# Low weight parts of two y phases made by GpSimd, unit by unit, in place of VectorE

**Profiler page.** The page is one execution under the profiler, slowest core; times in us unless marked ns, Lnnn a source line. Parts: engine busy times, 40 slices in busy tenths (PEclk is TensorE's granted clock), DMA queues, the critical chain, the costliest instruction groups (busy, mean ns, idle before and its releaser), DMA issues.

```text
span 1135.7 us, 18037 instructions
## 1 busy us (share of the span) xinstructions
PE 1049.3 (92%) x5760; PEld 854.3 (75%) x5760; DVE 812.2 (72%) x1177; ACT 700.0 (62%) x1246; POOL 533.4 (47%) x566
## 2 busy tenths in 40 slices
PE   6675879997998999998999999999899999999998
PEld 5565757885667888887888878876678888788886
DVE  6567616776974767955768948779858889488693
ACT  3344535656645667855659657777467787577763
POOL 5667638871076880167940555500745402565100
PEclk9888869998999999998999999999999999999999
DMA  9879635668646678746687543366543586433662
GB/s 303 243 214 286 219 116 166 202 196 282 192 145 209 188 232 274 226 137 199 193 273 245 161 148 97 95 217 191 153 148 98 157 257 191 152 93 111 192 213 88
DMA packets 180204, 213.04 MB, mean 188 GB/s; under 512 B 18064, under 2 KB 157328, under 8 KB 180112
## 3 DMA queue, kind: packets, MB, share of 16 engines
q1 hardware_dynamic: 180112, 211.89, 60.1%
HBM read 165.68 MB, written 46.14 MB: 187 GB/s over the span
## 4 chain that ended last, share of the span: by engine, by line
PE 70%; DMA 8%; DVE 7%; POOL 7%; ACT 3%; issue 3%; SPq 1%; ACTq 0%; DVEq 0%
PE ps L553 23%; PE ps L554 22%; PE ps L555 22%; DMA wraw<-in_w 4%; POOL wr L749 3%; DMA quarter<-in_w 3%; DVE hl L1094 2%; PE ps L523 2%; PE ps L535 1%; DVE wr L1014 1%; POOL prob L728 1%; DMA wraw<-w_scr 1%; ACT wr L823 1%; PE ps L548 1%; POOL prob L722 1%
## 5 line engine op out<-in xcount | busy, mean ns | idle before, releaser
L749 POOL TENSOR_TENSOR wr<-wraw,wr 128x256 fp32r<-128x256 f32 x384 | 354.3, 955 | 461.7 <-ACT wr L823 460.8
L553 PE MATMUL ps<-xs,wr 128*128 128x512 f32 x672 | 268.2, 399 | 24.3 <-ACT s L844 10.9
L553 PE MATMUL ps<-hl,wr 128*128 128x512 f32 x672 | 266.8, 397 | 11.5 <-DVE hl L1094 10.2
L1094 DVE TENSOR_TENSOR hl<-s,hl 128x512 fp32r<-128x512 f32 x336 | 230.5, 701 | 62.0 <-ACT hl L895 61.0
L554 PE MATMUL ps<-xs,wr 128*128 128x512 f32 x672 | 266.0, 396 | 0.0
L555 PE MATMUL ps<-xs,wr 128*128 128x512 f32 x672 | 265.5, 395 | 0.0
L823 ACT CAST wr<-wraw 128x512 fp32r<-128x512 f32 (+1 forms) x356 | 208.1, 595 | 91.1 <-DMA wraw<-w_scr 50.0
L554 PE MATMUL ps<-hl,wr 128*128 128x512 f32 x672 | 263.6, 392 | 0.0
L555 PE MATMUL ps<-hl,wr 128*128 128x512 f32 x672 | 263.4, 392 | 0.0
L895 ACT CAST hl<-s 128x512 fp32r<-128x512 f32 x336 | 201.5, 620 | 53.1 <-PE ps L555 51.6
L553 PEld LDWEIGHTS ps<-xs,wr 128*128 128x128 f32 x672 | 128.6, 191 | 60.0 <-POOL wr L749 17.5
(11 more groups left out here) (54 smaller groups left out, 1122.7 us busy)
## 6 DMA issues: line engine op xcount, KB each, us to landing
wraw<-w_scr SPq DMA_DIRECT2D x384, 128.0 KB, 3.0
wraw<-in_w SPq DMA_DIRECT2D x288, 128.0 KB, 2.4
wr<-l_scr SPq DMA_DIRECT2D x192, 128.0 KB, 3.3
quarter<-in_w SPq DMA_DIRECT2D x32, 512.0 KB, 5.0
w_scr<-wsum SPq DMA_DIRECT2D x32, 512.0 KB, 3.4
qk_sb<-in_qk SPq DMA_DIRECT2D x24, 640.0 KB, 8.8
l_scr<-wr SPq DMA_DIRECT2D x96, 128.0 KB, 2.3
v_sb<-in_v SPq DMA_DIRECT2D x24, 384.0 KB, 7.1
```

Of the source, the lines that this page charges most:

```text
L553: pe.matmul(ps, w_hi, x_hi_, start=first, stop=False, skip_group_check=True)
L749: pool.tensor_tensor(wr[:, n % WR, LO, :], wraw[:, n % WR, LO, :], wr[:, n % WR, HI, :].bitcast(F32), ALU.subtract).then_inc(w_lo, 1)
L1094: dve.tensor_tensor(hl[:, m % HR, LO, :], src[:, :], hl[:, m % HR, HI, :].bitcast(F32), ALU.subtract).then_inc(g_lo, 1)
```

**Starting point.**

| what | value |
|---|---|
| time, median of three runs | 1133.1 us (1132.65 to 1133.53) |
| the profiled execution: its own time, its span | 1137.58 us, 1135.7 us |
| PE busy | 1049.3 us (92%) |
| DVE busy | 812.2 us (72%) |
| ACT busy | 700.0 us (62%) |
| POOL busy | 533.4 us (47%) |
| DMA moved | 213.04 MB, 188 GB/s |

**Task.**

```python
x = attention(q, k, v, mem_k, mem_v)      # 3072 x 512
h = x @ moe_w_in                          # 512 -> 2048
x = (h - np.tanh(h)) @ moe_w_out          # 2048 -> 512
h = x @ moe2_w_in
g = np.maximum(h, 0.0) + alpha * np.minimum(h, 0.0)
out = g @ moe2_w_out
```

**Patch.** The 48 y units of blocks 0 and 3 that DVE made in pairs are made by POOL, one unit in each subtraction, in the loop in which it makes the others; it runs up to eight units ahead of the unit in whose turn it stands, as far as the high parts are there. The store and TensorE wait for POOL's semaphore. One set of sums of weight quarters moves from POOL's turn at (2, 4) to (2, 3) in block 0.

```diff
-POOL_LOW, DVE_LOW, STORED = 0, 1, 2
+MADE_LOW, KEPT_LOW, STORED = 0, 1, 2
@@ store_low
-                sp.wait_ge(v_lo, HIGH_DVE[n])
+                sp.wait_ge(kept_lo, low_count(n))
@@ weights_in, TensorE
-                elif low_by(n) == DVE_LOW:
-                    pe.wait_ge(v_lo, HIGH_DVE[n])
+                elif low_by(n) == KEPT_LOW:
+                    pe.wait_ge(kept_lo, low_count(n))
@@ weights_low, GpSimd
-                for n in [n for n in range(n0, min(n1, len(MADE))) if low_by(n) == POOL_LOW]:
+                for n in [n for n in range(n0, min(n1, len(MADE))) if low_by(n) != STORED]:
                     pool.wait_ge(w_hi, HIGH_AT[n] + 1)
                     pool.tensor_tensor(wr[:, n % WR, LO, :], wraw[:, n % WR, LO, :], wr[:, n % WR, HI, :].bitcast(F32),
-                                       ALU.subtract).then_inc(w_lo, 1)
+                                       ALU.subtract).then_inc(w_lo if low_by(n) == MADE_LOW else kept_lo, 1)
@@ GpSimd's loop
-                        if b == 0 and (i, p) in ((1, 7), (2, 4)):
+                        if b == 0 and (i, p) in ((1, 7), (2, 3)):
                             job_sums(job_at(b, PB - 1) + Y_ORDER.index(i) + 1)
@@ VectorE
-            def weights_low(n1):
-
-                while lows[0] < len(HIGHS) and HIGHS[lows[0]][0] < n1:
-                    group = HIGHS[lows[0]]
-                    lows[0] += 1
-                    if low_by(group[0]) == DVE_LOW:
-                        dve.wait_ge(w_hi, lows[0])
-                        at = slice(group[0] % WR, group[0] % WR + len(group))
-                        dve.tensor_tensor(wr[:, at, LO, :], wraw[:, at, LO, :], wr[:, at, HI, :].bitcast(F32),
-                                          ALU.subtract).then_inc(v_lo, 1)
@@ VectorE's y phase
                         t3_sum(b, p)
-                        weights_low(MADE["y", b, PB - 1, 1] + 3)
                         t2_sum(b, p)
                 for i in Y_ORDER[1:]:
                     for p in range(PB):
                         low(b, p, i)
-                        weights_low(MADE["y", b, p, i] + 3)
```

More of the change, by code:

```diff
@@ L142 @@
 UNIT_AT = list(MADE)
-POOL_LOW, DVE_LOW, STORED = 0, 1, 2
+MADE_LOW, KEPT_LOW, STORED = 0, 1, 2
 def low_by(n):
     kind, b, _, i = UNIT_AT[n]
-    return POOL_LOW if kind == "h" or i == 1 else DVE_LOW if b % NB == 0 else STORED
+    return MADE_LOW if kind == "h" or i == 1 else KEPT_LOW if b % NB == 0 else STORED
 def low_count(n):
@@ L175 @@
 HIGH_AT = {_n: at for at, group in enumerate(HIGHS) for _n in group}
[L176 to L180, removed]
 def y_unit(b, p, i):
@@ L320, in build @@
         w_lo = sem("w_lo")
-        v_lo = sem("v_lo")
+        kept_lo = sem("kept_lo")
         lo_in = [sem(f"lo_in{s}") for s in range(WR)]
@@ L385, in load_w @@
                     sp.wait_ge(made, n - WR + 1)
-                    if low_by(n - WR) == DVE_LOW:
+                    if low_by(n - WR) == KEPT_LOW:
                         sp.wait_ge(lo_stored[n % WR], 16 * slot_count(n - WR))
@@ L402, in load_w @@
                     sp.dma_start(wraw[:, n % WR, LO, :], src).then_inc(w_in[n % WR], 16)
-                if n >= 8 and low_by(n - 8) == DVE_LOW:
+                if n >= 8 and low_by(n - 8) == KEPT_LOW:
                     store_low(n - 8)
@@ L558, in weights_in @@
                 n = MADE[kind, b, p, i] - 1
-                if low_by(n) == POOL_LOW:
+                if low_by(n) == MADE_LOW:
                     pe.wait_ge(w_lo, low_count(n))
-                elif low_by(n) == DVE_LOW:
-                    pe.wait_ge(v_lo, HIGH_DVE[n])
+                elif low_by(n) == KEPT_LOW:
+                    pe.wait_ge(kept_lo, low_count(n))
                 else:
@@ L1002, in inverse_sum @@
                 dve.reciprocal(prcp[:, u % PR, :], rows[:, u % PR, :]).then_inc(rcp_ready, 1)
-            lows = [0]
-            def weights_low(n1):
-                while lows[0] < len(HIGHS) and HIGHS[lows[0]][0] < n1:
-                    group = HIGHS[lows[0]]
-                    lows[0] += 1
-                    if low_by(group[0]) == DVE_LOW:
-                        dve.wait_ge(w_hi, lows[0])
-                        at = slice(group[0] % WR, group[0] % WR + len(group))
-                        dve.tensor_tensor(wr[:, at, LO, :], wraw[:, at, LO, :], wr[:, at, HI, :].bitcast(F32),
-                                          ALU.subtract).then_inc(v_lo, 1)
             def add11(b, p):
```

**Effect.** Change in run time: +2.1%.

The changed kernel takes 1158.42 us (median of four runs, 1155.26 to 1159.9) against 1133.32 us before: the ratio is 1.0212, with a 95% interval of 1.0183 to 1.0241, so it is slower by about 25 us.

The account below looks back on a forecast made before the run. VectorE sets the pace in two y phases and GpSimd's subtractions add to it: per phase 14 us leave, 35 come, 5 pass beneath and 6 find room, +10; two give +20, less 2: 1151 us, between 1128 and 1180 us.

Parts of the forecast that it names:

- The two engines must be added up, not overlapped: Y phases of blocks 0 and 3: GpSimd hardly advances while VectorE subtracts SBUF to SBUF, so their times add.
- one GpSimd subtraction stood 5.18 us: Kernel before, block 0's y phase: with VectorE busy all the time, one subtraction holds GpSimd 5.18 us, unfinished at 320 us.
- GpSimd gets on at a tenth of its speed, and TensorE would wait for GpSimd: Y phases: GpSimd runs at about a tenth of its speed while VectorE subtracts SBUF to SBUF; TensorE then waits for GpSimd.
- the eight subtractions in 21.4 us: Kernel before, end of the y phase: GpSimd's eight subtractions for the next block take 21.40 us, 2.7 us each.
- 20 us net for two phases, less 2: Blocks 0 and 3: +10 us per phase gives +20; 2 us off, as GpSimd is no longer held to VectorE's place.
- 14 us of gain: Each y phase: VectorE, which sets the pace, loses 24 pairs at 0.6 us, about 14 us.
- 24 us of price: Each y phase: 48 GpSimd subtractions at 0.72 us, 35 us, less 5 beneath VectorE and about 6 finding room early.
- 5 that pass beneath VectorE: Each y phase: about 5 us of GpSimd's 35 us pass beneath VectorE, leaving +16 us if the sum bound the phase.
- 6 that find room: Each y phase: the first pass's low parts find room before VectorE fills up, about 6 us, reducing +16 to +10 us.
- the 0.72 us for each subtraction: Y phases: one single-unit GpSimd subtraction costs 0.72 us where VectorE leaves room; 48 make 35 us per phase.
- The two phases are alike: The y phases of blocks 0 and 3 are each charged +10 us, together +20 us.
- The strongest way to the other side, 1118 us: Y phases: GpSimd's subtractions slip into VectorE's gaps, freeing TensorE, 5 to 10 us per phase back; chance of faster 0.14.

**Why the prediction came out right, and where its reasons did not.**

The kernel became slower by about 25 us, 1133.3 to 1158.4 us; 1151 us was forecast, with a range of 1128 to 1180 us. The main cause is sharing: GpSimd's subtractions hold up VectorE's. With zeros written by GpSimd in place of the 96 subtractions, everything else as changed, the kernel took 1122.2 us, 36 us less. A second cause, which the forecast missed, gives about half of the net loss: two sets of sums of weight quarters, which GpSimd makes, SyncE stores in DRAM and loads again as weight units, came late. With only these put ahead of the low parts the kernel took 1146.5 us, 12 us less.

**The two engines must be added up, not overlapped: right.** It was read from a row in which one GpSimd subtraction stood 5.18 us in a window where VectorE was full. In the changed kernel VectorE's 512-wide subtractions took 1.1 to 1.2 us while GpSimd subtracted, and 0.68 us where it had a pause. With zeros, which GpSimd writes without reading, they stayed at 0.69 us. The section "SBUF: two separate sides" of the Trainium skill's page "SBUF — State Buffer" states that a VectorE operation with two SBUF inputs and a GpSimd operation that reads SBUF exclude each other for a whole instruction, whoever comes first. The trace agrees, 1.22 against 0.69 us, and so does the run with zeros.

**GpSimd gets on at a tenth of its speed, and TensorE would wait for GpSimd: wrong.** The rows of before showed GpSimd starved by a VectorE that never paused; but the eight subtractions in 21.4 us, read as 2.7 us each, were one of 16.1 us and seven of 0.7 to 1.2 us. In the changed kernel they take turns: GpSimd makes a low part in 1.1 us, and VectorE pays. By the rows of its matmuls TensorE waited 23.3 us for VectorE's tiles from 240 to 345 us and not for GpSimd; where VectorE was full, the matmuls started 0.15 us behind the end of VectorE's tile, and GpSimd's low part had been ready 8.7 us or more before. About 16 us of the 23.3 are three long waits in which VectorE was itself waiting (see the term that was missing). Whoever adds up two engines' work still has to ask which of them loses the turn: here the one on the critical path.

**The size of the sharing, 20 us net for two phases, less 2: too large.** With the two sets of sums put ahead, which leaves sharing alone, the kernel stood at 1146.5 us, 12.5 us over the kernel before beside it (1134.0 us). With the sums ahead and zeros it stood at 1114.1 us. So taking the work from VectorE is worth 20 us (1134.0 to 1114.1), and sharing costs 32.5 us, which contains all that a subtraction costs over a zero. Per phase the forecast set 14 us of gain against 24 us of price (35, less 5 that pass beneath VectorE and 6 that find room); in the profiles it was 13.1 against 14.5 us in block 3 and 13.6 against 18.9 us in block 0. By the profiles the gain was well sized (by the medians it is 10 us a phase), and the price was 5 to 10 us a phase too large. The term that was mis-sized is the 0.72 us for each subtraction. VectorE was busy 18 us longer although 52 operations, about 29 us of its work (44 at 0.6 us, eight half-size ones at 0.33), had left it; spread over the 96 subtractions that is about 0.5 us each, and 48 x 0.5 = 24 us a phase, less the 11 us that the forecast let pass, is 13 us: an estimate, as the 11 us weren't measured by themselves. (The pairs were 26 operations a phase, not 24, which leaves the 14 us as they are.)

**The two phases are alike: wrong.** The change made in block 3 alone cost 1.9 us, 1.0027 of the time before, with an interval of 1.0002 to 1.0052. Block 3 up to the end of its first y product got 3.6 to 4.5 us shorter in every kernel in which VectorE doesn't make its low parts, and with the change the rest got longer by 5.8 us. Block 0, whose phase also holds the late sums, got 16.2 us longer.

**The term that was missing: 12 us of order.** The diff moved one set of sums from one turn of GpSimd's loop to the turn before it, and the forecast put nothing on it. What counts is not the turn: before, GpSimd had no low parts to make in that part of the loop and came to the sums as soon as their quarters had landed. Now eight more low parts stand ahead of the first set and twelve ahead of the second, and they wait for high parts that ScalarE makes at TensorE's pace. Measured from the block's first matmul the sets came 2.8 and 12.9 us later; the store of each and the loads behind it in SyncE's program came late too. TensorE stood still for 4.3 us instead of 0.6 behind the first set and for 7.0 us instead of not at all behind the second; a wait of 4.6 us between them was there before (5.25 us). Part of the price is clock: in the two 20 us windows of the stalls the granted clock was 0.75 and 0.74, against 0.83 and 1.00 in the same windows of the kernel before, and after the wait that ended at 276.04 us the matmuls stand 0.43 us apart for 4 us, on the chain, which is the lower level (1.2 GHz); late in the phase they stand 0.23 us apart.

So the time came within 8 us of the forecast partly by luck, through two errors of opposite sign: sharing 6 us too dear (18 against 12.5), and an order worth 12 us not seen.

**The strongest way to the other side, 1118 us, if GpSimd's work slips into VectorE's gaps: fell.** It is near what the kernel takes when neither cost is there, with zeros in place of the subtractions and the sums ahead: 1114.1 us.

**What to carry to other kernels.**

Before work goes from VectorE to GpSimd, see what both operations read: if VectorE subtracts from SBUF to SBUF at that place, each GpSimd operation that reads SBUF may lengthen a VectorE operation by most of its own time (here about 0.5 of 0.72 us), and an engine that gets rid of work can end up busier (812 to 830 us with 52 instructions fewer). And look at everything else that stands in the receiving engine's program: work that came at once on an idle engine now stands behind waits, so put what feeds a long chain (sum, store, load, copy) ahead of what has slack. A test that keeps the waits and signals but takes away the reads, and another that mends the order alone, tell the two apart.

**What the runs showed of the hardware.**

Who gets the turn isn't fixed. In the kernel before, one GpSimd subtraction stood from 314.82 us for 16.1 us while VectorE's operations of 128x512 followed one another at 0.6 us without a stretch, and ended only when VectorE came to additions with an operand in PSUM (from 330.26 us):

```profile
314.82 16.12 POOL wr L749
```

```profile
330.26 2.48 DVE L1105 TENSOR_TENSOR yst<-yst,ps 128x512 f32<-128x512 f32 x4
```

In the changed kernel, with VectorE just as full, the engines alternated operation by operation for most of the phase. What decides between the two wasn't tried. It means that a long GpSimd operation in a trace shows exclusion, but not its price.
